# First heads of an attention and mixture-of-experts kernel: loads, mask rows, clears and gate weights rearranged, high parts of two heads copied by VectorE, noise loaded later

## Chip, cores and metric

The kernel runs on one core of one Trainium2 chip. The metric is the device time of one execution in microseconds; shown is the median of three runs, and a profiled execution with its own time.

## The reference, cut to what matters

Four sequences of 576 tokens, 8 heads of 64 columns each (32 heads in all), pass through attention with a block mask, then a routed mixture of 8 experts (top 2), then a dense MLP.

```python
scores = scale * np.matmul(q, k.transpose(0, 1, 3, 2))
mask = block_i >= block_j            # blocks of 64 positions
scores = np.where(mask, scores, -1000000000.0)
scores = scores - np.max(scores, axis=-1, keepdims=True)
attn = np.exp(scores)
attn = attn / (np.sum(attn, axis=-1, keepdims=True) + 1e-09)
x = np.matmul(attn, v)               # heads side by side: 2304 x 512
...
logits = x @ w_gate
noise_scale = np.log1p(np.exp(x @ w_noise))
noisy_logits = logits + noise_scale * noise
top2 = np.argpartition(-noisy_logits, 2, axis=1)[:, :2]
...                                  # experts: relu(x @ w1[e]) @ w2[e], weighted
...                                  # MLP: (h * clip(h + 3, 0, 6) / 6) @ w_out, h = x @ w_in
```

## The kernel before, in words

Everything is written out by hand: each engine has its own program (a block function for SyncE, GpSimd, ScalarE, VectorE and TensorE), and semaphores order them. An engine runs its program strictly in order, so a wait holds all that is written behind it. All loads and on-chip copies of the attention part are issued by SyncE (SP), in the order in which they stand.

The attention part goes over 32 heads h, in pairs for the loads. q and k of a head are split into a high part (rounded copy) and a low part (what is left). Four tiles hold them, in a ring of 5 heads: `q_aux` and `k_aux` have the high parts in rows 0 to 63, mask rows in rows 64 to 95 and one more row (96) that in `k_aux` is ones and in `q_aux` becomes the row maximum; `q_lh` and `k_hl` have low and high parts in their two halves.

What each engine does for the heads:

- SP: `load_qk(pair)` brings q (288 KB) and k twice (2 x 288 KB), `load_vt` and `load_v` bring v in two layouts, `copy_parts(h)` copies `k_hl` rows 0 to 63 to `k_aux` and `q_aux` rows 0 to 63 to `q_lh` rows 64 to 127 by two DMAs of 144 KB, once ScalarE has made the high parts (`hi_done`). It also loads the first four weight units of 512 KB (`load_w`, tile `stage`) and the noise (eight narrow DMAs, L399 and L402).
- ScalarE: `high_q(h)`, `high_k(h)` make the high parts (L617, L622); `max_row(h)` copies the row of maxima from PSUM to `q_aux` row 96 (L628, L629); `exps(h)` makes the exponentials (L638). Its order from head 3 on is high_q(h), max_row(h-3), high_k(h), exps(h-3).
- GpSimd: makes the mask rows in `ex` (L494 to L502), `ident` and the cleared `gates`, then `low_parts(h)` (L525, L530), after four heads some constants (`const_ready`), and later the splits of weight units.
- VectorE: clears the pads (L750 to L768), then per head five `row_max` (L777) on the five tiles of score maxima, `v_gates` (L784), `head_out`.
- TensorE: one loop over h from -2 to 31. Pass h does the matmuls of `maxima(h+2)` (L1036, five tiles, two on 288 columns for tile 4), `max_row(h+1)` (L1060), `scores(h+1)` (L1076, L1077) and `outputs(h)` (L1093). In every second pass it also does `v_gates` (L1048), which multiplies v with the gate weights. A pass is written below as pass -2, pass -1, pass 0 and so on.

After the last head come the routing (VectorE), the expert tiles and the MLP, which the change does not touch, but for the place where the noise is loaded.

Of the kernel before, what the change touches and what calls it, by code (L numbers as in the profile page):

```python
# [5 lines left out]
P = 128  # L6
# [9 lines left out]
def build_attention_moe(nc, q_t, k_t, v, v_t, w_gate, w_noise, noise, w1, w2, w_in, w_out, out):  # L16
# [3 lines left out]
    E = w_gate.shape[1]  # L20
# [29 lines left out]
    AUX = BLK  # L50

# [25 lines left out]
    with ExitStack() as ctx:  # L77
# [44 lines left out]
        gates = sb(att, "gates", [P, DC, WN], F32)  # L122
        negmax = [sb(att, f"negmax{i}", [P, FULL, MROW + 2], F32R) for i in range(2)]
# [77 lines left out]
        gate_loaded = sem("gate_loaded")  # L201
        noise_loaded = sem("noise_loaded")
        qk_loaded = [sem(f"qk_loaded{i}") for i in range(2)]
        v_loaded = [sem(f"v_loaded{i}") for i in range(2)]
# [75 lines left out]

        EXP_PARTS = [(0, 448), (448, 896), (896, 1408), (1408, 1600)]
# [7 lines left out]
        def st_view(h, n, lo, hi):  # L289

            at = EXP_PARTS[n][0]
            return bank[:, ST_BANK + (4 * h + n) % 3, lo - at:hi - at]

# [20 lines left out]
        def _(sp):  # L314
# [5 lines left out]
            def load_qk(pair):  # L320
                par = pair % 2
                if pair >= 2:
                    sp.wait_ge(lo_done, 4 * (pair - 1))
                src = [x[2 * pair:2 * pair + 2].rearrange("h d s -> d h s") for x in (q_t, k_t)]
# [37 lines left out]
            def load_w(n, src):  # L362
# [21 lines left out]
            with nc.allow_non_contiguous_dma(reason="narrow rows"):  # L384
                for i, src in enumerate((w_gate, w_noise)):
                    for h in range(2):
                        sp.dma_start(gates[h * DH:(h + 1) * DH, :, h * G2 + i * E:h * G2 + (i + 1) * E],
                                     src.rearrange("(c h p) e -> h p c e", h=2, p=DH)[h]).then_inc(gate_loaded, 16)
            copy_parts(0)
            copy_parts(1)  # L390
# [4 lines left out]
            sp.wait_ge(const_ready, 1)  # L395
            with nc.allow_non_contiguous_dma(reason="narrow rows"):
                nzv = nz[:].rearrange("p (b t) e -> p b t e", b=B)
                for b in range(B):
                    sp.dma_start(nzv[:, b, 0:FULL, :],  # L399
                                 noise[b * S:b * S + FULL * P, :].rearrange("(t p) e -> p t e", p=P)  # L400
                                 ).then_inc(noise_loaded, 16)
                    sp.dma_start(nzv[0:BLK, b, FULL, :], noise[b * S + FULL * P:(b + 1) * S, :]  # L402
                                 ).then_inc(noise_loaded, 16)

            for h in range(2, BH):
# [73 lines left out]
        def _(pool):  # L479
# [8 lines left out]
            def then(ins):  # L488
# [5 lines left out]
            then(g.memset(ex[0][0:32, 0:SP_], 1.0))  # L494
            then(g.affine_select(out=ex[0][0:32, 0:SP_], in_=ex[0][0:32, 0:SP_], compare_op=ALU.is_ge, fill=0.0,
                                 base=0, pattern=[[1, SP_]], channel_multiplier=-P))
            g.affine_select(out=ex[0][0:32, 0:SP_], in_=ex[0][0:32, 0:SP_], compare_op=ALU.is_ge, fill=0.0,
                            base=BLK - 1, pattern=[[-1, SP_]], channel_multiplier=P).then_inc(rows_made, 1)
            then(g.memset(ex[1][0:32, 0:SP_], NEG))
            then(g.affine_select(out=ex[1][0:32, 0:SP_], in_=ex[1][0:32, 0:SP_], compare_op=ALU.is_ge, fill=0.0,  # L500
                                 base=-BLK, pattern=[[1, SP_]], channel_multiplier=-P))
            g.affine_select(out=ex[1][0:32, 0:SP_], in_=ex[1][0:32, 0:SP_], compare_op=ALU.is_ge, fill=0.0,  # L502
                            base=P - 1, pattern=[[-1, SP_]], channel_multiplier=P).then_inc(rows_made, 1)
            then(g.memset(ident[:], 0.0))
            g.affine_select(out=ident[:], in_=ident[:], compare_op=ALU.not_equal, fill=1.0,
                            base=0, pattern=[[-1, P]], channel_multiplier=1).then_inc(ident_made, 1)
            g.memset(gates[:], 0.0).then_inc(gates_zeroed, 1)
# [98 lines left out]
        def _(act):  # L606
            a = nc.scalar
            act.wait_ge(ident_made, 1)
            a.activation(ident_r[:], ident[:], ACT.Copy).then_inc(ident_ready, 1)

            def high_q(h):

                par, i, r = h // 2 % 2, h % 2, h % RING
                act.wait_ge(qk_loaded[par], 48 * (h // 4) + 48)
# [25 lines left out]
            for h in range(3):  # L640
                high_q(h)
                high_k(h)
            for h in range(3, BH + 3):
# [103 lines left out]
        def _(dve):  # L747
            d = nc.vector

            d.memset(q_aux[0:DH, :, S:SP_].bitcast(F32), 0.0)  # L750
            d.memset(q_aux[MROW:MROW + 1, :, S:SP_].bitcast(F32), 0.0)
            d.memset(q_lh[:, :, S:SP_].bitcast(F32), 0.0)
            d.memset(k_hl[:, :, S:SP_].bitcast(F32), 0.0)
            d.memset(k_aux[0:DH, :, S:SP_].bitcast(F32), 0.0)
            d.memset(k_aux[MROW:MROW + 1, :, 0:S].bitcast(F32), 1.0)
            d.memset(k_aux[MROW:MROW + 1, :, S:SP_].bitcast(F32), 0.0)
            for i in range(2):
                d.memset(negmax[i][:].bitcast(F32), 0.0)
                d.memset(v_tr[i][:, S:SP_], 0.0)
                d.memset(v_aug[i][BLK:P, :, FULL, :], 0.0)  # L760
                d.memset(v_aug[i][0:BLK, :, FULL, DH:ON], 0.0)
                d.memset(v_aug[i][:, :, 0:FULL, DH:ON], 0.0)
                d.memset(v_all[i][:, 2 * NT * ON:], 0.0)
                d.memset(ex[i][:, EXC:EXW], 0.0).then_inc(pads_ready, 1)
            dve.wait_ge(pads_ready, 2)
            for i in range(2):
                d.memset(v_aug[i][:, :, 0:FULL, DH:DH + 1], 1.0)
                d.memset(v_aug[i][0:BLK, :, FULL, DH:DH + 1], 1.0).then_inc(pads_ready, 1)  # L768
            dve.wait_ge(pads_ready, 4)
# [40 lines left out]
            def maxima(h, before=None):  # L810
# [6 lines left out]
                row_max(h, 2, 0)  # L817
                row_max(h, 3, 1)
# [191 lines left out]
        def _(pe):  # L1010
# [8 lines left out]

            def maxima(h, tiles):  # L1020
# [32 lines left out]
            def max_row(h):  # L1053
# [3 lines left out]
                if h >= 1:  # L1057
                    pe.wait_ge(row_placed, h)
# [229 lines left out]
```

## Time and profile before

| | |
|---|---|
| median of 3 runs | 1246.09 us (1244.62 to 1247.55) |
| profiled execution, its own time | 1245.77 us |
| its span, first to last instruction | 1244.1 us |
| TensorE matmul busy | 1135.7 us (91%) |
| VectorE busy | 481.9 us (39%) |
| ScalarE busy | 407.2 us (33%) |
| GpSimd busy | 219.0 us (18%) |
| granted TensorE clock, mean | 0.967 |

The span is what the trace covers; the time of the execution is 1.7 us more. Busy time of an engine is the sum over its instructions. "Releaser" in the rows is what ended the idle time ahead of an instruction, inferred from semaphore events; for a wait on several semaphores it is the last by the profile, which can be the wrong one. Times in rows are from the span's start.

### The profile page before, as it was taken

The page shows a single profiled execution, that of the slowest core. Times are in us where ns is not written, and L with a number is a line of the kernel's source. Part 1 is how long each engine was busy: PE and PEld are TensorE (multiplying, and loading weights), DVE is VectorE, ACT ScalarE, POOL GpSimd, SP SyncE. Part 2 cuts the span into 40 slices and gives each one's busy share as a digit, 9 for nine tenths or more (in the row PEclk, how much of TensorE's full clock was granted, in tenths as well). Part 3 has the DMA queues.
Part 4 walks back from the last instruction along what each step waited for, and adds up shares of the span by engine and source line. Part 5 has one row for each costly group of instructions (what it writes and reads, how often), then busy time and mean ns, then how long its engine had stood idle before and what let it go on. Part 6 is the DMA issues. An engine that isn't in the chain of part 4 may idle for free.

```text
span 1244.1 us, 17886 instructions
## 1 busy us (share of the span) xinstructions
PE 1135.7 (91%) x6649; PEld 1040.7 (84%) x6650; DVE 481.9 (39%) x894; ACT 407.2 (33%) x755; POOL 219.0 (18%) x200
## 2 busy tenths in 40 slices
PE   2799999962699999999999999849999999999998
PEld 2699999952598989888898989649999999999997
DVE  3255555545234343434333333344333333333322
ACT  2355555530223232323333332323222222222322
POOL 5264646303301010101010101041001010100000
PEclk9999999986699999999999999959999999999999
DMA  8578876500634343434342524251011111010000
GB/s 209 117 177 193 211 175 154 134 20 4 221 118 152 116 150 124 152 110 152 126 157 104 194 96 139 94 169 35 17 43 35 43 34 42 20 39 0 26 1 26
DMA packets 82146, 128.38 MB, mean 103 GB/s; under 512 B 31712, under 2 KB 41008, under 8 KB 82096
## 3 DMA queue, kind: packets, MB, share of 16 engines
q1 hardware_dynamic: 73024, 95.96, 27.2%
q0 software_dynamic: 6768, 21.26, 5.7%
q10 hardware_dynamic: 2304, 10.49, 2.0%
q8 instruction: 32, 0.52, 0.2%
q14 instruction: 18, 0.15, 0.0%
HBM read 86.94 MB, written 30.49 MB: 94 GB/s over the span
## 4 chain that ended last, share of the span: by engine, by line
PE 89%; DVE 3%; DMA 3%; issue 1%; ACT 1%; POOL 1%; SPq 1%; POOLq 0%; ACTq 0%; DVEq 0%
PE bank L1018 23%; PE bank L1017 23%; PE bank L1016 23%; PE bank L1093 9%; PE bank L1036 3%; PE bank L1077 2%; PE bank L1076 2%; PE bank L1048 2%; PE bank L1156 1%; PE bank L1060 1%; PE bank L1213 1%; DMA xg<-x_rows,idx 1%; DMA gb<-y_slots,route_tok 1%; DMA k_raw<-in_k_t 1%; DVE xtl L912 1%
## 5 line engine op out<-in xcount | busy, mean ns | idle before, releaser
L987 DVE SCALAR_TENSOR_TENSOR gg<-tt,bank 128x384 f32<-128x384 f32 x96 | 53.1, 554 | 208.0 <-ACT tt L727 208.0
L777 DVE TENSOR_REDUCE negmax<-bank 128x1 fp32r<-128x576 f32 (+4 forms) x160 | 83.5, 541 | 129.7 <-PE bank L1036 129.7
L1093 PE MATMUL bank<-v_aug,ex 128*128 128x128 f32 x960 | 131.5, 280 | 0.0
L1093 PEld LDWEIGHTS bank<-v_aug,ex 128*128 128x128 f32 x960 | 124.0, 195 | 2.4
L727 ACT ACTIVATE tt<-bank 128x384 f32<-128x384 f32 x96 | 47.2, 492 | 235.7 <-PE bank L1018 235.7
L638 ACT ACTIVATE ex<-bank 128x448 f32<-128x448 f32 (+2 forms) x128 | 60.9, 502 | 81.5 <-PE bank L1077 81.5
L1036 PE MATMUL bank<-k_aux,q_aux 96*128 96x288 f32 (+2 forms) x192 | 61.0, 374 | 28.3 <-DMA q_lh<-q_aux 26.2
L931 DVE SCALAR_TENSOR_TENSOR ht0l<-bank,ht0h 128x320 fp32r<-128x320 f32 x64 | 30.8, 490 | 139.8 <-ACT ht0h L680 139.8
L1016 PE MATMUL bank<-xth,wa 128*128 128x320 f32 x256 | 80.2, 313 | 1.5 <-DVE xtl L912 1.5
L1017 PE MATMUL bank<-xtl,wa 128*128 128x320 f32 x256 | 80.0, 312 | 0.0
L1018 PE MATMUL bank<-xth,wa 128*128 128x320 f32 x256 | 79.8, 312 | 0.0
L1016 PE MATMUL bank<-xth,wb 128*128 128x320 f32 x256 | 79.1, 309 | 0.0
L1017 PE MATMUL bank<-xtl,wb 128*128 128x320 f32 x256 | 79.0, 309 | 0.0
L1018 PE MATMUL bank<-xth,wb 128*128 128x320 f32 x256 | 79.0, 309 | 0.0
L680 ACT ACTIVATE ht0h<-bank 128x320 fp32r<-128x320 f32 x64 | 27.3, 438 | 152.7 <-PE bank L1018 152.7
L931 DVE SCALAR_TENSOR_TENSOR ht1l<-bank,ht1h 128x320 fp32r<-128x320 f32 x64 | 31.4, 490 | 108.4 <-ACT ht1h L680 108.4
L680 ACT ACTIVATE ht1h<-bank 128x320 fp32r<-128x320 f32 x64 | 28.1, 438 | 135.0 <-PE bank L1018 135.0
L573 POOL DMA_DIRECT2D idx<-slot_token x9 | 5.3, 594 | 369.4 <-DVE xtl L912 352.4
L596 POOL DMA_INDIRECT ga<-y_slots,route_tok x18 | 18.1, 1005 | 295.4 <-DVE x L963 237.8
L1016 PE MATMUL bank<-x2t0h,wa 128*128 128x384 f32 x192 | 66.7, 347 | 1.5 <-DVE x2t0l L969 1.5
L1018 PE MATMUL bank<-x2t0h,wa 128*128 128x384 f32 x192 | 65.7, 342 | 0.0
L1017 PE MATMUL bank<-x2t0l,wa 128*128 128x384 f32 x192 | 65.6, 342 | 0.0
(188 smaller groups left out, 2904.1 us busy)
## 6 DMA issues: line engine op xcount, KB each, us to landing
stage<-in_moe_w SPq DMA_DIRECT2D x64, 512.0 KB, 3.4
y_slots<-zeros SPq DMA_DIRECT2D x40, 256.0 KB, 2.4
k_raw<-in_k_t SPq DMA_DIRECT2D x32, 288.0 KB, 5.2
y_slots<-ybuf ACTq DMA_DIRECT2D x8, 768.0 KB, 3.3
q_raw<-in_q_t SPq DMA_DIRECT2D x16, 288.0 KB, 4.0
v_tr<-in_v_t SPq DMA_DIRECT2D x16, 288.0 KB, 5.2
k_aux<-k_hl SPq DMA_DIRECT2D x32, 144.0 KB, 2.6
q_lh<-q_aux SPq DMA_DIRECT2D x32, 144.0 KB, 2.9
```

What stands on the lines that cost most here:

```text
L638: a.activation(ex[h % 2][:, lo:hi], st_view(h, n, lo, hi), ACT.Exp, scale=SCALE).then_inc(exp_done, 1)
L680: a.activation(ht[f % 2][0][:, i * HALF:(i + 1) * HALF], bank[:, 5 + (SUB + n) % 3, 0:HALF], ACT.Relu).then_inc(h_hi, 1)
L727: a.activation(tt[:], bank[:, 3 + f % 4, 0:T2], ACT.Relu, bias=0.5, scale=1.0 / 6.0).then_inc(relu_ready, 1)
L777: d.reduce_max(negmax[h % 2][:, at[0], at[1]:at[1] + 1], max_view(t), AX.X, negate=True).then_inc(max_done, 1)
L931: d.scalar_tensor_tensor(out=at[1], in0=bank[:, 5 + (SUB + n) % 3, 0:HALF], scalar=0.0, in1=at[0].bitcast(F32), op0=ALU.max, op1=ALU.subtr ...
L987: d.scalar_tensor_tensor(out=gg[f % 2][:], in0=tt[:], scalar=1.0, in1=bank[:, 3 + f % 4, 0:T2], op0=ALU.min, op1=ALU.mult).then_inc(g_read ...
L1016: t_.matmul(dst, ah, bh, start=start, stop=False)
L1017: t_.matmul(dst, ah, bl, start=False, stop=False)
L1018: return t_.matmul(dst, al, bh, start=False, stop=stop)
L1036: last = t_.matmul(view[:, c0:c1], q_aux[0:MROW, r, t * P:(t + 1) * P], k_aux[0:MROW, r, c0:c1], start=True, stop=True)
L1048: last = t_.matmul(flat[:, VG_AT + t * 2 * G2:VG_AT + t * 2 * G2 + WN], v_tr[pair % 2][:, t * P:(t + 1) * P], gates[:, pair % DC, :], star ...
L1093: last = t_.matmul(bank[:, O_BANK + i, t * ON:t * ON + WN], ex[h % 2][:, at:at + P], v_all[pair % 2][:, v_at:v_at + WN], start=c == 0, sto ...
```

## The change

1. The loads of pair 0 are split by head (6 DMAs of 144 KB instead of 3 of 288 KB), with a semaphore for each head (`head_loaded`).
2. The mask rows and the extra row are made together in two scratch tiles of 33 rows: VectorE fills them (`head_lg` and `xo` are used as scratch), GpSimd cuts the bands with four selects. For heads 0 and 1 VectorE copies them into `q_aux` and `k_aux` (`mask_rows`); for ring places 2 to 4 six DMAs of 33 rows do (`rows_sent`). Before, two DMAs wrote rows 64 to 95 of all five places, and VectorE cleared or filled row 96 of all.
3. For heads 0 and 1 VectorE also makes the copies of the high parts, straight from the loaded q and k (`high_copies`), in place of `copy_parts(0)` and `copy_parts(1)` by DMA.
4. VectorE clears only the q pads and `negmax` first; the other pads (`other_pads`) come between the maxima of tile 0 and tile 1 of head 0.
5. The gate weights come in one DMA (32 KB, joined and laid out on the host side by a transpose), and VectorE places them in `gates`, at the end of `other_pads`. TensorE's first `v_gates` moves behind the last tile of `maxima(0)` and waits for it.
6. The noise loads go from before `copy_parts(2)` to the pass h = 10 of SP's loop.
7. ScalarE makes `ident_r` after the first head's high parts, not first.

```diff
+                if pair == 0:
+                    for h in range(2):
+                        sp.dma_start(q_raw[0][:, h, :], q_t[h]).then_inc(head_loaded[h], 16)
+                        for at in (slice(0, DH), slice(DH, P)):
+                            sp.dma_start(k_raw[0][at, h, :], k_t[h]).then_inc(head_loaded[h], 16)
+                    return
...
             load_qk(0)
-            sp.wait_ge(rows_made, 1)
-            sp.dma_start(q_aux[AUX:AUX + 32, :, :].bitcast(F32), ex[0][0:32, 0:SP_].unsqueeze(1).to_broadcast(
-                [32, RING, SP_])).then_inc(rows_placed, 16)
+            sp.dma_start(gate_raw[:], w_gates).then_inc(gate_loaded, 16)
+            load_vt(0)
+            load_qk(1)
+            load_v(0)
             sp.wait_ge(rows_made, 2)
-            sp.dma_start(k_aux[AUX:AUX + 32, :, :].bitcast(F32), ex[1][0:32, 0:SP_].unsqueeze(1).to_broadcast(
-                [32, RING, SP_])).then_inc(rows_placed, 16)
-            load_qk(1)
-            load_vt(0)
-            load_v(0)
-            sp.wait_ge(gates_zeroed, 1)
...
-            copy_parts(0)
-            copy_parts(1)
+            for r in range(EARLY, RING):
+                for dst, src in zip((q_aux, k_aux), mask_src):
+                    sp.dma_start(dst[AUX:MROW + 1, r, :].bitcast(F32), src).then_inc(rows_sent, 16)
             load_vt(1)
             load_v(1)
             for u in range(STG):
                 load_w((u, u, True), w_src(0, u))
-            sp.wait_ge(const_ready, 1)
...
+                if h == 10:
+                    load_noise()
...
+            pool.wait_ge(rows_zeroed, 2)
...
+            def mask_rows(r):
+                for n, dst in enumerate((q_aux, k_aux)):
+                    dve.wait_ge(rows_made, n + 1)
+                    d.tensor_tensor(dst[AUX:MROW + 1, r, :], mask_src[n], mask_src[n], ALU.max).then_inc(rows_placed, 1)
+            def high_copies(h):
+                wait_loaded(dve, h)
+                for dst, src in ((k_aux[0:DH, h, 0:S], k_raw[0][0:DH, h, :]), (q_lh[DH:P, h, 0:S], q_raw[0][:, h, :])):
+                    d.tensor_tensor(dst, src, src, ALU.max).then_inc(early_high, 1)
...
+            dve.wait_ge(pads_ready, 2)
+            for h in range(EARLY):
+                mask_rows(h)
+                high_copies(h)
...
                 row_max(h, 2, 0)
+                if h == 0:
+                    other_pads()
                 row_max(h, 3, 1)
...
                     if t == 4:
-                        pe.wait_ge(copied[r], 32 * (h // RING) + 32)
+                        pe.wait_ge(hi_done, 2 * h + 1)
+                        if h < EARLY:
+                            pe.wait_ge(rows_placed, 2 * h + 2)
+                            pe.wait_ge(early_high, 2 * h + 1)
+                        else:
+                            pe.wait_ge(copied[r], 32 * copies(h))
+                        if h == EARLY:
+                            pe.wait_ge(rows_sent, 32 * (RING - EARLY))
```

SyncE, from the loads of pair 1 to the copies of head 2. Before (v_aug is the tile of v, nz that of the noise):

```order
L387 DMA gates<-in_moe_w_noise 64x4x8 x2
L350 DMA k_aux<-k_hl 64x576 [waits hi_done]
L351 DMA q_lh<-q_aux 64x576
L350 DMA k_aux<-k_hl 64x576 [waits hi_done]
L351 DMA q_lh<-q_aux 64x576
L332 DMA v_tr<-in_v_t 128x576
L339 DMA v_aug<-in_v 128x4x64 x2
L342 DMA v_aug<-in_v 64x2x64
L370 DMA stage<-in_moe_w 128x1024 x4
L399 DMA nz<-in_moe_noise 128x4x8 [waits const_ready]
L402 DMA nz<-in_moe_noise 64x8
```

And after the change (head_lg and xo are the scratch of the mask rows; one pair of the three that read alike is shown):

```order
L366 DMA v_aug<-in_v 128x4x64 x2
L369 DMA v_aug<-in_v 64x2x64
L408 DMA q_aux<-head_lg 33x640 [waits rows_made]
L408 DMA k_aux<-xo 33x640
...
L359 DMA v_tr<-in_v_t 128x576
L366 DMA v_aug<-in_v 128x4x64 x2
L369 DMA v_aug<-in_v 64x2x64
L397 DMA stage<-in_moe_w 128x1024 x4
L377 DMA k_aux<-k_hl 64x576 [waits hi_done]
L378 DMA q_lh<-q_aux 64x576
L352 DMA q_raw<-in_q_t 64x2x576 [waits early_high,lo_done]
```

The copies of heads 0 and 1 and the noise no longer stand ahead of head 2's copies; head 2's copies and the loads of pair 2 stand right behind the four weight units.

VectorE, from its first instruction to the first maximum, after the change (before, 25 clears stood there, and nothing else):

```order
L789 MEMSET head_lg 32x640
L790 MEMSET head_lg 1x576
L791 MEMSET head_lg 1x64
...
L792 MEMSET q_aux 64x5x64
L794 MEMSET negmax 128x392 x2
L779 TENSOR_TENSOR q_aux<-head_lg 33x640 [waits rows_made,pads_ready]
L779 TENSOR_TENSOR k_aux<-xo 33x640 [waits rows_made]
L786 TENSOR_TENSOR k_aux<-k_raw 64x576 [waits head_loaded0]
L786 TENSOR_TENSOR q_lh<-q_raw 64x576
...
L786 TENSOR_TENSOR k_aux<-k_raw 64x576 [waits head_loaded1]
L786 TENSOR_TENSOR q_lh<-q_raw 64x576
L829 TENSOR_REDUCE negmax<-bank 128x1 [waits max_ready] x4
```

Eight copies now stand ahead of the first maximum, and the remaining clears behind its fourth.

TensorE, its first matmuls, before:

```order
L1036 MATMUL bank<-k_aux,q_aux 128x288 [waits rows_placed,copied0,pads_ready,ident_ready]
L1036 MATMUL bank<-k_aux,q_aux 128x288
L1036 MATMUL bank<-k_aux,q_aux 128x512 [waits max_done]
L1036 MATMUL bank<-k_aux,q_aux 128x384 [waits max_done]
L1036 MATMUL bank<-k_aux,q_aux 128x128
L1048 MATMUL bank<-gates,v_tr 128x128 [waits gate_loaded,max_done,vt_loaded0]
L1048 MATMUL bank<-gates,v_tr 128x128 x4
L1036 MATMUL bank<-k_aux,q_aux 128x256 [waits max_done]
```

and after:

```order
L1101 MATMUL bank<-k_aux,q_aux 128x288 [waits rows_placed,early_high,hi_done,pads_ready]
L1101 MATMUL bank<-k_aux,q_aux 128x288
L1101 MATMUL bank<-k_aux,q_aux 128x512 [waits max_done]
L1101 MATMUL bank<-k_aux,q_aux 128x384 [waits max_done]
L1101 MATMUL bank<-k_aux,q_aux 128x128
L1101 MATMUL bank<-k_aux,q_aux 128x256 [waits max_done]
L1113 MATMUL bank<-gates,v_tr 128x128 [waits gate_placed,max_done,vt_loaded0]
L1113 MATMUL bank<-gates,v_tr 128x128 x4
```

The first matmul no longer waits for a DMA copy, and the gate matmuls stand last in the pass.

## Rows read from the trace of the kernel before

**Rows 1.** Chain of work that ended last, start us, us, what; 19 to 47 us

```profile
19.64 0.83 PE bank L1036 x2
...
26.54 0.82 PE bank L1036 x2
...
29.67 1.42 POOL k_hl L530
32.02 0.38 SPq L399
...
36.57 0.60 SPq L350
...
39.80 0.85 PE bank L1036 x2
...
44.35 2.17 issue
46.52 0.66 PE bank L1076
```

**Rows 2.** Timeline of TensorE: start us, busy us, instruction, waits ahead of it

```profile
23.02 2.47 PE L1048 MATMUL bank<-gates,v_tr 128*128 128x128 f32 x10 [0.40 <-issue]
...
32.78 0.42 PE L1077 MATMUL bank<-q_aux,k_aux 97*128 97x192 f32 x1
...
54.37 0.51 PE L1036 MATMUL bank<-k_aux,q_aux 96*128 96x288 f32 x2
...
107.35 1.28 PE L1048 MATMUL bank<-gates,v_tr 128*128 128x128 f32 x10
...
110.37 0.51 PE L1036 MATMUL bank<-k_aux,q_aux 96*128 96x288 f32 x2
```

**Rows 3.** Timeline of SyncE's queue, DMA issues

```profile
12.73 3.53 SPq L387 DMA_DIRECT2D gates<-in_moe_w_noise  x2
...
98.79 0.51 SPq L350 DMA_DIRECT2D k_aux<-k_hl  x1
```

**Rows 4.** Timeline of ScalarE, head 4's high part

```profile
44.90 0.68 ACT L617 ACTIVATE q_aux<-q_raw 64x576 fp32r<-64x576 f32 x1 [11.22 <-DMA k_raw<-in_k_t]
```

**Rows 5.** Windows: length, busy (count) by engine, granted clock, DMA share, GB/s

```profile
0.00:10.00 10.00, 0.00 (x0) 0.01 (x1) 6.91 (x26) 3.75 (x7) 6.45 (x14) 1.00 0.79 164
10.00:20.00 10.00, 0.36 (x1) 0.39 (x2) 0.00 (x0) 2.09 (x4) 7.59 (x7) 1.00 1.02 206
...
24.00:28.00 4.00, 3.12 (x14) 2.67 (x13) 1.26 (x3) 0.00 (x0) 0.00 (x0) 1.00 1.00 400
```

**Rows 6.** Groups of VectorE's instructions by line and shape: busy us, mean ns

```profile
L922 DVE TENSOR_TENSOR wa<-stage,wa 128x1024 fp32r<-128x1024 f32 x32 | 39.3, 1227 | 14.2 <-ACT wa L672 14.2
...
L755 DVE MEMSET k_aux<- 1x2880 f32 x1 | 2.5, 2458 | 0.6 <-issue 0.6
...
L753 DVE MEMSET k_hl<- 128x320 f32 x1 | 0.3, 325 | 0.0
```

**Rows 7.** Timeline of GpSimd, two of the four selects

```profile
1.61 0.71 POOL L495 TENSOR_SCALAR_AFFINE_SELECT ex<-ex 32x640 f32<-32x640 f32 x1
...
2.39 0.71 POOL L497 TENSOR_SCALAR_AFFINE_SELECT ex<-ex 32x640 f32<-32x640 f32 x1
```

**Rows 8.** DMA issues from 0 to 3.2 us: KB each, us from issue to landing

```profile
k_raw<-in_k_t SPq DMA_DIRECT2D x2, 288.0 KB, 5.0
```

**Rows 9.** Timeline of VectorE, the maxima of head 0

```profile
20.58 0.76 DVE L777 TENSOR_REDUCE negmax<-bank 128x1 fp32r<-128x576 f32 x1 [11.24 <-PE bank L1036]
...
22.22 1.35 DVE L777 TENSOR_REDUCE negmax<-bank 128x1 fp32r<-128x512 f32 x3 [0.89 <-PE bank L1036]
25.74 0.42 DVE L777 TENSOR_REDUCE negmax<-bank 128x1 fp32r<-128x256 f32 x1 [2.16 <-PE bank L1036]
26.08 0.31 DVE L784 COPY v_aug<-bank 128x160 f32<-128x160 f32 x1
```

**Rows 10.** Tile q_lh from 95 to 115 us, its copies by DMA

```profile
DMA to landing us min/median/max: 2.5/3.7/4.1
```

More of the change, by code:

```diff
@@ L13, with build_attention_moe @@
 AX = mybir.AxisListType
-def build_attention_moe(nc, q_t, k_t, v, v_t, w_gate, w_noise, noise, w1, w2, w_in, w_out, out):
+def build_attention_moe(nc, q_t, k_t, v, v_t, w_gates, noise, w1, w2, w_in, w_out, out):
     BH, DH, S = q_t.shape
     N, D = out.shape
-    E = w_gate.shape[1]
+    E = noise.shape[1]
     F = w1.shape[2]
@@ L50, in build_attention_moe @@
     AUX = BLK
+    EARLY = 2
     TM = 640
@@ L201, in build_attention_moe @@
         gate_loaded = sem("gate_loaded")
+        gate_placed = sem("gate_placed")
+        early_high = sem("early_high")
+        rows_sent = sem("rows_sent")
+        rows_zeroed = sem("rows_zeroed")
         noise_loaded = sem("noise_loaded")
         qk_loaded = [sem(f"qk_loaded{i}") for i in range(2)]
+        head_loaded = [sem(f"head_loaded{i}") for i in range(2)]
         v_loaded = [sem(f"v_loaded{i}") for i in range(2)]
@@ L394, in _, with load_noise @@
                 load_w((u, u, True), w_src(0, u))
-            sp.wait_ge(const_ready, 1)
[L396 to L403, printed above, removed]
+            def load_noise():
+                sp.wait_ge(const_ready, 1)
+                with nc.allow_non_contiguous_dma(reason="narrow rows"):
+                    nzv = nz[:].rearrange("p (b t) e -> p b t e", b=B)
+                    for b in range(B):
+                        sp.dma_start(nzv[:, b, 0:FULL, :],
+                                     noise[b * S:b * S + FULL * P, :].rearrange("(t p) e -> p t e", p=P)
+                                     ).then_inc(noise_loaded, 16)
+                        sp.dma_start(nzv[0:BLK, b, FULL, :], noise[b * S + FULL * P:(b + 1) * S, :]
+                                     ).then_inc(noise_loaded, 16)
             for h in range(2, BH):
@@ new lines, in _, with other_pads @@
+            d.memset(q_aux[0:DH, :, S:SP_].bitcast(F32), 0.0)
+            for i in range(2):
+                d.memset(negmax[i][:].bitcast(F32), 0.0).then_inc(pads_ready, 1)
+            dve.wait_ge(pads_ready, 2)
+            for h in range(EARLY):
+                mask_rows(h)
+                high_copies(h)
+            def other_pads():
+                d.memset(q_lh[:, :, S:SP_].bitcast(F32), 0.0)
+                d.memset(k_hl[:, :, S:SP_].bitcast(F32), 0.0)
+                d.memset(k_aux[0:DH, :, S:SP_].bitcast(F32), 0.0)
+                for i in range(2):
+                    d.memset(v_tr[i][:, S:SP_], 0.0)
+                    d.memset(v_aug[i][BLK:P, :, FULL, :], 0.0)
+                    d.memset(v_aug[i][0:BLK, :, FULL, DH:ON], 0.0)
+                    d.memset(v_aug[i][:, :, 0:FULL, DH:ON], 0.0)
+                    d.memset(v_all[i][:, 2 * NT * ON:], 0.0)
+                    d.memset(ex[i][:, EXC:EXW], 0.0).then_inc(pads_ready, 1)
+                dve.wait_ge(pads_ready, 4)
+                for i in range(2):
+                    d.memset(v_aug[i][:, :, 0:FULL, DH:DH + 1], 1.0)
+                    d.memset(v_aug[i][0:BLK, :, FULL, DH:DH + 1], 1.0).then_inc(pads_ready, 1)
+                dve.wait_ge(pads_ready, 6)
+                dve.wait_ge(gates_zeroed, 1)
+                dve.wait_ge(gate_loaded, 16)
+                for h in range(2):
+                    rows = slice(h * DH, (h + 1) * DH)
+                    d.tensor_copy(gates[rows, :, h * G2:(h + 1) * G2], gate_raw[rows]).then_inc(gate_placed, 1)
@@ L1018, in three, with copies @@
                 return t_.matmul(dst, al, bh, start=False, stop=stop)
+            def copies(h):
+                return h // RING + (h % RING >= EARLY)
             def maxima(h, tiles):
```

78 lines of the change are left out of this document (40 added, 38 removed).

## Prediction
> **What bounds the kernel now.** I read the chain of waits first. TensorE starts the first maxima at 19.64 us, pass -1 at 26.54 and pass 0 at 39.80 [rows 1]; pass -1 had ended at 33.2 [rows 2]. The reader is to see that between 33.2 and 39.8 TensorE has no work: head 2's copies were issued at 36.57 only, behind 4.55 us of noise issues (32.02 to 36.57), which had waited for GpSimd's constants, which stood behind head 3's low part [rows 1]. Then comes a hole of 2.17 us ahead of the first scores of pass 0 [rows 1]. The row says "issue", but the scores wait for ScalarE's row of maxima, and ScalarE made head 4's high part at 44.90, after 11.22 us of waiting for the loads of pair 2 [rows 4]; 1.62 us later the scores began. Those loads too stood behind the noise.
>
> The timeline of TensorE comes second. Pass 1 starts at 54.37 and pass 9 at 110.37 [rows 2]: 56.0 us for four pairs of passes, 14.0 a pair, without a gap. From 54.37 on TensorE sets the pace, and whatever the change wins is what pass 1 starts earlier. Before that TensorE is also slow: the ten gate matmuls take 2.47 us at 23.02 and 1.28 at 107.35 [rows 2], with 1.00 granted early as well, by the row of the windows from 24 to 28 us [rows 5]. I take the durations as the better witness: the lower level, 1.2 GHz, early and 2.4 GHz later. The change of level fell inside pass 0: it took 14.57 us, 2.17 of them idle, so 12.4 of work, against some 7.5 for such a pass later (half of a pair's 14.0, and 0.5 for the gate matmuls that every second pass has).
>
> The windows come third: 164 GB/s in the first 10 us, 206 in the next 10, 400 while the weight units land [rows 5]. The DMA engines are full nearly all the way to 28 us. This is the resource to watch next.
>
> **The sum, step by step.**
>
> *First matmul.* VectorE now fills the scratch rows. A clear costs 0.325 us for 320 elements and 2.458 for 2880 [rows 6], so 0.59 for 640, 0.54 for 576 and 0.11 for 64: two sets are 2.5 us, from 1.05 to 3.6. Four selects follow on GpSimd, 0.78 apart (1.61 to 2.39) [rows 7]: the q rows are made at 5.2, the k rows at 6.75. VectorE's pads and `negmax` (0.33 + 2 x 0.39) lie under that. The copies are VectorE tensor-tensor instructions: no such row of this size exists. 1227 ns for 1024 elements [rows 6] gives 0.77 for 640 and 0.69 for 576. So k rows 7.5, `k_aux` 8.2, first matmul at 8.3, 11.3 us earlier than 19.64. Head 0's loads are half of what landed 5.0 us after an issue of 0.9 to 2.4 [rows 8], so about 5.3: they are not what ends last. The eight small clears and the DMA copies taken out cost nothing elsewhere; removing 576 KB of copies and 305 KB of mask rows helps the DMA (below).
>
> *Head 0's maxima.* They stand behind VectorE's second set of copies (0.69 + 2 x 0.77 + 2 x 0.69 after 8.2), so the first runs from 11.8 to 12.6, where it had been at 20.58 to 21.34 [rows 9]: 8.75 us earlier. 2.5 us of the gain are given back here. The next three end at 14.8 (before 23.57) [rows 9].
>
> *Clears and gates.* `other_pads` is 2.8 us of clears (3 x 0.33 and 2 x 0.91), four tiny ones (0.25) and two small copies with their waits (about 0.4, taken like the 0.31 us copy [rows 9]): to 18.2. Then the maximum of tile 1 (0.42), so TensorE's gate matmuls run from 18.7 to 21.2, VectorE's copy to 21.5 [rows 2, 9]. Pass -1 starts at 21.6 against 26.54: 4.9 us earlier. The cover of these 3.4 us was VectorE's idle time before the first matmul; it is gone, and they now lie on the path. GpSimd's low parts of head 0 (2 x 1.42 [rows 1] after 8.0) are done by 11 and stay hidden.
>
> *Pass -1* took 6.65 us to its end at 33.2 [rows 2]. It ends at 28.25.
>
> *Head 2's copies.* Ahead of them in SP's order: 5.59 MB (5,455 KB). Before, 6.48 MB had landed by 28.5, the sum of the windows. The 0.89 MB less, at 206 GB/s, is 4.3 us: 24.2. The copies take 1.4 more: 25.6. They are in time for 28.25, so the 6.6 us hole closes; bound of this step 0 to 3 us late.
>
> *Pair 2's loads*, 0.885 MB behind them: 4.3 us more, 29.9, with landing about 30.3. Head 4's high part then, and 1.62 us later the scores of pass 0 can go: 31.95 at the earliest. TensorE reaches them 4.55 us after the start of the pass at the lower level (39.80 to 44.35 [rows 1]), at 32.8, or in 2.3 at the higher, at 30.6. So the 2.17 us hole is covered or shrinks to at most 1.4.
>
> *Rest of pass 0.* From scores to pass 1 it took 7.85 us (46.52 to 54.37 [rows 1, 2]), with the clock rising some 4 us in; at the higher level throughout 5.3 (of the 4.9 us by which the pass exceeds 7.5, the 4.55 us ahead of the hole hold 2.3, which leaves 2.6 to take off). In the new order passes -1 and 0 follow without a hole, so I expect the rise at about the scores. Pass 1 starts between 37.2 (loads bind, full clock) and 40.65 (as late a rise as before); I take 38.5. **15.9 us earlier** than 54.37, gain bounds 13.7 to 17.2.
>
> The Trainium skill (TensorE: Matmul & The Clock Gate, Part 1) says that the array has just these two rates, and comes to the full one once it has lately been kept busy. The sum of durations above agrees on the two levels. By that rule the hole at 33.2 cost its own length and a later rise as well, and the gain goes to the upper of my bounds.
>
> *Noise at h = 10.* Eight issues, 4.55 us of SP's time. Copies of a head are issued long before they are used: those of head 11 at 98.79 [rows 3], landed 2.5 to 4.1 later [rows 10], used at 110.37 [rows 2]. 7.5 us of slack hide it; cost 0. Without it: up to 4.55.
>
> Profiled execution: 1245.77 - 15.9 = 1229.9 us, span 1228.2. Its own time lies 0.3 under the median of 1246.09, which is nothing beside the bounds.
>
> **Rivals.**
>
> *A. The clock rises as late as before* (12.4 us of work in pass 0). For it: 5 us of nearly closed work before 33.2 and 4.55 after 39.8 did not bring the rise before. Pass 1 at 40.65, gain 13.7: 1232.1. Chance 0.20.
>
> *B. The DMA queue sets the pace.* If the 6.77 MB up to pair 2's loads go at 206 GB/s throughout, from 2.4, they land at 35.3; scores at 37.0, pass 1 at 42.3 to 44.9, gain 10.8: 1235.0. Against it: the 400 GB/s row. The Trainium skill (DMA: Bandwidth & Descriptors, Queues, rings and completion order) says that each DMA engine takes the descriptors of a ring in order, so that copies issued behind 2 MB of weights wait for them however small they are. Chance 0.15.
>
> *C. The noise loads stall SP amid the heads, and the kernel is slower.* Two gate loads of 256 narrow pieces each held SP for 3.53 us [rows 3], with full DMA queues as they are in the middle of the attention part; the noise has 2,304 such pieces, so 15.9 us at that rate. Less 7.5 slack, 8.4 come back: 1238.3. It turns to slower only if SP is held over 7.5 + 15.9 = 23.4 us, say 25: 1245.77 + 1.6 = 1247.4. Chance of the first 0.03, of slower 0.02.
>
> *D. The change doesn't do what it says*: VectorE's eight copies and the clears behind them move the start of pass -1 hardly at all, for instance if VectorE and GpSimd hinder each other, and the copies of head 2 are late. Gain 0 to 2: 1245. Nothing in the rows shows such hindering. Chance 0.02.
>
> *E. More than the sum*: VectorE's steps overlap and the clock is up in pass -1, gain 18 to 19: 1227. Chance 0.06.
>
> **Numbers.** The forecast itself, gain 14.5 to 17.5, has 0.52: 1229.9 us. The range has to hold A and most of B and E: 1226 to 1237; it leaves out C, D and the slow end of B. The measurement tells 0.2% (2.5 us) from no change. All cases but slower C and D are faster by more: faster 0.96, same 0.02, slower 0.02.
>
> **What would show it.** In the new profile: first matmul at 8 to 9 us; first maximum at about 12; gate matmuls starting at 18 to 19.5; pass -1 at 21 to 22.5; no hole of over 1 us ahead of pass 0; head 4's high part at 30 to 32; pass 1 at 37 to 41; 56.0 us for the four pairs after it, the noise pass included; routing and experts as long as before. A first matmul after 10, a wait of TensorE for head 2's copies, or a gap near the noise loads would prove a step wrong.

## The result, and the profile after

The changed kernel runs in 1237.57 us (median of 7, 1232.44 to 1239.68) against 1245.06 for the kernel before (7 runs): 7.5 us or 0.6% less by the medians. The ratio is 0.9925 (95% interval 0.9903 to 0.9946), 0.75%, which is what the means give (1236.04 against 1245.36, 9.3 us): three of the seven times lie at 1232.4 to 1233.2, the other four at 1237.6 to 1239.7. I had forecast 15.9 us; by the medians less than half of it came, by the means some 60%, and 1237.57 lies 0.6 above the top of my range. The profiled execution took 1238.39 us, so it is of the upper four; its span is 1236.7, which is 7.4 less than before, and it is these 7.4 us that are explained below.

The chain of waits of the changed kernel (start us, us, what) shows the first 28 us, where before GpSimd, SP and DMA stood (pieces called "issue", of 0.04 us and less, are left out between the lines):

```profile
7.66 0.82 DVE k_aux L779
8.52 0.75 DVE k_aux L786
9.30 0.75 DVE q_lh L786
10.08 1.91 DVE q_aux L779
11.99 1.94 DVE k_aux L779
13.97 1.85 DVE k_aux L786
15.85 1.84 DVE q_lh L786
17.72 0.77 DVE negmax L829
...
24.79 2.49 PE bank L1113 x10
...
27.78 0.83 PE bank L1101 x2
```

The same two kinds of VectorE instruction take 0.75 to 0.82 us for head 0 and 1.84 to 1.94 for head 1. The timeline of GpSimd tells what began in between: the low parts.

```profile
9.31 2.00 POOL L550 TENSOR_TENSOR q_lh<-q_raw,q_aux 64x576 fp32r<-64x576 f32 x1
11.38 1.87 POOL L555 TENSOR_TENSOR k_hl<-k_raw,k_hl 64x576 fp32r<-64x576 f32 x1
13.33 1.87 POOL L550 TENSOR_TENSOR q_lh<-q_raw,q_aux 64x576 fp32r<-64x576 f32 x1
15.28 1.80 POOL L555 TENSOR_TENSOR k_hl<-k_raw,k_hl 64x576 fp32r<-64x576 f32 x1
```

They too are longer than alone (1.42 in [rows 1]), and again short (1.40 at 19.02) once VectorE has finished its copies. The timeline of TensorE (start us, busy us, instruction, wait ahead) answers to [rows 2]:

```profile
9.41 0.82 PE L1101 MATMUL bank<-k_aux,q_aux 96*128 96x288 f32 x2 [9.41 <-DVE k_aux L786]
18.53 1.22 PE L1101 MATMUL bank<-k_aux,q_aux 96*128 96x512 f32 x3 [8.30 <-DVE negmax L829]
...
34.18 0.73 PE L1101 MATMUL bank<-k_aux,q_aux 96*128 96x288 f32 x2
...
43.36 0.51 PE L1101 MATMUL bank<-k_aux,q_aux 96*128 96x288 f32 x2
...
107.95 0.94 PE L1164 MATMUL bank<-v_aug,ex 128*128 128x128 f32 x6 [1.31 <-DMA v_aug<-in_v]
```

TensorE starts 10.2 us earlier than before and then waits 8.3 us for the first maximum. Pass -1 starts at 27.78, 1.2 us *later* than the 26.54 of [rows 1]. Pass 0 starts at 34.18, without the hole before it, and pass 1 at 43.36: 11.0 us earlier than 54.37. From there the gain shrinks:

| us | before | after | gain |
|---|---|---|---|
| first matmul | 19.64 | 9.41 | 10.2 |
| pass -1 | 26.54 | 27.78 | -1.2 |
| pass 0 | 39.80 | 34.18 | 5.6 |
| pass 1 | 54.37 | 43.36 | 11.0 |
| first matmul of the routing | 275.52 | 266.09 | 9.4 |
| first matmul of the experts | 327.14 | 318.63 | 8.5 |
| end of the span | 1244.1 | 1236.7 | 7.4 |

1.6 us go between pass 1 and the routing. SP's timeline shows the noise loads, and what they push:

```profile
85.78 0.60 SPq L419 DMA_DIRECT2D nz<-in_moe_noise  x1
...
92.33 0.60 SPq L377 DMA_DIRECT2D k_aux<-k_hl  x1
...
99.37 0.99 SPq L366 DMA_DIRECT2D v_aug<-in_v  x2
```

The eight issues hold SP for 6.5 us, not 4.55. All that follows is bunched, v's loads for two passes later are issued at 99.37 and land up to 7.5 us after issue, and TensorE waits for them 1.31 us before 107.95. The last 2 us go in parts that the change does not touch. 0.9 of them go between the routing and the experts, where the second half of the routing's table matmuls takes 4.42 us instead of 2.67, at the lower clock. Before:

```profile
296.05 2.67 PE L1148 MATMUL bank<-col_hot,row_tok 128*80 128x256 f32 x21 [1.36 <-DVE col_hot L895]
```

After:

```profile
286.63 4.42 PE L1219 MATMUL bank<-col_hot,row_tok 128*80 128x256 f32 x21 [1.22 <-DVE col_hot L949]
```

Another 0.5 goes in the first expert tile, where the clock comes up later. Of the 0.6 behind it, 0.3 stands in TensorE's wait for VectorE ahead of the MLP (16.0 us against 15.7); the rest has no place that I found.

The windows of one 4 us stretch, begun 2.0 us behind the first expert matmul, show the clock in the first expert tile (length, busy times of the five rows PE to POOL with their counts, granted clock, DMA share, GB/s). Before:

```profile
329.14:333.14 4.00, 4.00 (x20) 4.00 (x20) 0.49 (x1) 0.47 (x2) 1.50 (x2) 0.65 0.07 6
```

After:

```profile
320.63:324.63 4.00, 4.00 (x16) 4.00 (x16) 0.49 (x1) 0.44 (x1) 1.59 (x2) 0.50 0.08 14
```

TensorE is busy throughout in both, with 20 matmuls at a mean clock of 0.65 and 16 at 0.50, the lower level.

### The profile page after: what moved, and what is told of

Same layout as the page of the kernel before. It is cut to its first block, busy times and chain, and to the rows that moved or that the text cites. A ratio compares the mean times of both kernels' runs of the same rounds, so it can differ in the third digit from the quotient of the medians.

```text
span 1236.7 us, 17946 instructions
## 1 busy us (share of the span) xinstructions
PE 1135.5 (92%) x6649; PEld 1040.7 (84%) x6650; DVE 493.3 (40%) x907; ACT 407.1 (33%) x755; POOL 220.3 (18%) x198
## 4 chain that ended last, share of the span: by engine, by line
PE 90%; DVE 5%; DMA 3%; issue 1%; ACT 1%; POOL 1%; POOLq 0%; SPq 0%; ACTq 0%; DVEq 0%
PE bank L1072 23%; PE bank L1071 23%; PE bank L1070 23%; PE bank L1164 9%; PE bank L1101 3%; PE bank L1148 2%; PE bank L1147 2%; PE bank L1113 2%; PE bank L1227 1%; PE bank L1284 1%; PE bank L1127 1%; DMA xg<-x_rows,idx 1%; DMA gb<-y_slots,route_tok 1%; DMA v_aug<-in_v 1%; DVE xtl L966 1%
```

## Experiments

Twelve runs, told in the order in which they ran but for the second repeat, which was the last. "Pass 1" is the start of that pass in the profile, "routing" the start of the rank matmul, the first matmul of the routing.

**The changed kernel again.** No edit, two more profiles.

> The changed kernel once more, with a profile of its own, because its seven times stand in two groups: 1232.4 to 1233.2 (3 runs) and 1237.6 to 1239.7 (4 runs), some 5 us apart, and the profile is of the upper group. Theory P (the groups come from the clock of TensorE, which rises or falls at another moment in parts that the change does not touch): up to 250 us this profile is the same within 1 us (first matmul 9.4, pass -1 at 27.8, pass 1 at 43.4), and a profile of the lower group would differ in the granted clock of a stretch behind the attention part. Theory Q (the groups come from the first 45 us, where VectorE and GpSimd hinder each other by chance): a profile of the lower group has pass 1 some 4 us earlier, at about 39. The times again fall in both groups.

Measured: 1236.28 us (1233.45 to 1239.52, 6 runs), ratio 0.9926 (0.9909 to 0.9943). Pass -1 at 27.77, pass 1 at 42.68, the wait for v 1.3 us, span 1235.4. The first 28 us repeat to 0.02 us, so theory Q (VectorE and GpSimd hinder each other more in some executions) has no support; the times now spread instead of standing in two groups.

> The changed kernel a third time, for one more profile, since its times spread over 1232.4 to 1239.7 and both profiles so far are of the upper half (1237.1 and 1238.4). If this one falls in the lower half: theory P (clock in parts that the change does not touch) has the same start of pass 1 (42.7 to 43.4) and the same wait of 1.3 us for v, and a tail after the attention part that is 3 to 5 us shorter; theory Q has pass 1 under 40; theory R (the noise loads cost a different amount each time) has no wait for v. If it falls in the upper half, the question stays open.

Measured last: 1236.04 us (1234.1 to 1237.22), ratio 0.9938 (0.9921 to 0.9955); profile of 1235.46: pass -1 at 27.76, pass 1 at 42.93, wait for v 1.6, expert tiles from 317.25. Of the 2.9 us by which its span is under the first profile's, 0.4 stand at pass 1 (0.2 of which the longer wait for v takes back), 1.1 come between the routing and the first expert matmul, 1.5 behind that. Between 320 and 325 us the granted clock is 0.97 here and 0.54 in the first profile. That fits theory P in kind. No profile of an execution of 1233 was had, so what makes those is open.

**GpSimd waits for VectorE's early copies.**

```diff
+            pool.wait_ge(early_high, 2 * EARLY)
             for h in range(4):
                 low_parts(h)
```

> GpSimd starts the low parts only when VectorE's early copies are done. Theory 1 (a VectorE instruction with two SBUF inputs and a GpSimd instruction that reads SBUF exclude each other, which is why VectorE's copies of head 1 took 1.8 to 2.0 us instead of 0.75 to 0.82): the four copies of head 1 take 0.75 to 0.82 each, the first maximum of head 0 starts at about 13.4 instead of 17.7, pass -1 at about 23.5 instead of 27.8, GpSimd's low parts take 1.4 instead of 1.8 to 2.0, and the time is some 4 us less than the changed kernel's. Theory 2 (VectorE is slowed by something else, such as the DMA traffic that writes the same tiles): the copies stay at 1.8 to 2.0, and the time is the same.

Measured: 1233.45 us (1232.98 to 1236.78), ratio 0.9911 (0.9895 to 0.9927). VectorE's timeline, head 1's copies and the first maximum, and further down the gate weights:

```profile
10.08 0.82 DVE L780 TENSOR_TENSOR q_aux<-head_lg 33x640 fp32r<-33x640 f32 x1
10.82 0.82 DVE L780 TENSOR_TENSOR k_aux<-xo 33x640 fp32r<-33x640 f32 x1
11.68 0.75 DVE L787 TENSOR_TENSOR k_aux<-k_raw 64x576 fp32r<-64x576 f32 x1
12.46 0.75 DVE L787 TENSOR_TENSOR q_lh<-q_raw 64x576 fp32r<-64x576 f32 x1
13.24 0.76 DVE L830 TENSOR_REDUCE negmax<-bank 128x1 fp32r<-128x576 f32 x1
...
19.35 1.56 DVE L822 COPY gates<-gate_raw 64x64 f32<-64x64 f32 x2
```

GpSimd's first low part, behind them:

```profile
13.36 1.40 POOL L550 TENSOR_TENSOR q_lh<-q_raw,q_aux 64x576 fp32r<-64x576 f32 x1 [4.13 <-issue]
```

The same DMAs, the same tiles, and the copies are back at 0.75 to 0.82: theory 1. The first maximum is 4.5 us earlier, GpSimd's low parts take 1.40. The two gate copies, which had been 0.41 us with GpSimd idle, now fall beside its work and take 1.56, so pass -1 gains 3.3 us (24.45), not 4.5. Pass 1 at 39.89, span 1231.3.

**The noise back in its old place** (in the changed kernel, ahead of the loop over heads).

```diff
+            load_noise()
             for h in range(2, BH):
                 copy_parts(h)
...
-                if h == 10:
-                    load_noise()
```

> The noise loads back where they were, ahead of head 2's copies; all else as changed. Theory 1 (most of the gain comes from freeing head 2's copies of the noise and of the constants before it): SP waits for the constants until about 33.2, issues noise until 37.8, head 2's copies land at about 41, pass 0 starts at 41 instead of 34.2, and the hole ahead of its scores is back (loads of pair 2 issued at 39, landed at 45, scores at 47): pass 1 at about 54.5 as in the kernel before, time 1245, no gain left of the change. Theory 2 (the earlier first matmul is worth something by itself): time under 1242.

Measured: 1246.09 us (12 runs), ratio 1.0007 (0.9998 to 1.0016). TensorE's timeline:

```profile
27.78 0.82 PE L1100 MATMUL bank<-k_aux,q_aux 96*128 96x288 f32 x2 [0.51 <-DVE v_aug L835]
...
41.03 0.82 PE L1100 MATMUL bank<-k_aux,q_aux 96*128 96x288 f32 x2 [6.64 <-issue]
...
47.38 0.41 PE L1146 MATMUL bank<-q_lh,k_hl 128*128 128x384 f32 x1 [1.83 <-issue]
...
50.11 2.34 PE L1112 MATMUL bank<-gates,v_tr 128*128 128x128 f32 x10
...
54.27 0.52 PE L1100 MATMUL bank<-k_aux,q_aux 96*128 96x288 f32 x2
```

Both holes are back (a wait on several semaphores is again told as "issue"), pass 1 is where it was before the change, and all the gain is gone, although TensorE started at 9.42. Theory 1, to 0.25 us. The rows also show the clock: behind the hole of 1.83 us the first scores take 0.41 us (full speed), and the gate matmuls 2.7 us later take 2.34 and not 1.28. The granted clock is 1.00 from 46 to 48 us, 0.77 in the next 2 us and 0.50 from 50 to 52, so here it fell behind a hole, with TensorE at work again.

**The noise at head 28.**

```diff
-                if h == 10:
+                if h == 28:
                     load_noise()
```

> The noise loads at head 28 instead of head 10, where the DMA engines carried 49 to 64 GB/s less by the windows of both kernels. Theory 1 (the noise loads cost 1.3 us, TensorE's only wait between pass 1 and the end of the attention part, for v at 106.6): that wait is gone, the last pass ends 1.3 to 1.6 us earlier, time 1.3 us less. Theory 2 (the wait for v comes from the queue being full anyway): the wait stays near 106 and the time is the same within 0.5 us.

Measured: 1233.04 us (1231.82 to 1233.65), ratio 0.9904 (0.9888 to 0.9919). No wait of TensorE from pass 1 to the routing: 221.18 us between them against 222.73 in the changed kernel and 221.15 before. v's loads are issued at 97.99 and land in 5.4 to 5.5 us. So head 10 costs 1.6 us by the profile. The medians differ by more (3 to 4.5 us); the second table matmuls take 2.67 us here, and more of the difference I can't place.

**ScalarE copies head 1's high parts** (base: noise at 28).

```diff
                 mask_rows(h)
-                high_copies(h)
+                if h == 0:
+                    high_copies(h)
...
+                if h == 1:
+                    for dst, src in ((k_aux[0:DH, h, 0:S], k_raw[0][0:DH, h, :]),
+                                     (q_lh[DH:P, h, 0:S], q_raw[0][:, h, :])):
+                        a.activation(dst, src, ACT.Copy).then_inc(act_high, 1)
...
+            pool.wait_ge(rows_placed, 2 * EARLY)
```

> Noise at head 28 as in the run before; ScalarE instead of VectorE copies the high parts of head 1, and GpSimd waits with the low parts until VectorE has placed the mask rows. Theory 1 (mutual exclusion of VectorE and GpSimd put the hold on the first maximum): the first maximum starts at about 11.7 instead of 17.7, pass -1 at about 22.9 instead of 27.8. Then a new bound shows: the loads of pair 2, behind the four weight units, land at about 32.8 as in the run with GpSimd waiting (ScalarE's high part of head 4 started there), so pass 0, from 29.3, waits for its scores until 34.6: a wait of 0.7 to 1.5 us ahead of them, and pass 1 starts at 39.5 to 40 instead of 43.3. Span 1226.5 to 1228 against 1230.2. Theory 2 (no DMA bound): pass 1 at about 38.4.

Measured: 1231.85 us (1230.36 to 1233.34), ratio 0.9893 (0.9877 to 0.9909), span 1228.7. First maximum at 11.68, pass -1 at 22.88, and then the new bound, in the timelines of ScalarE and TensorE:

```profile
32.64 0.68 ACT L642 ACTIVATE q_aux<-q_raw 64x576 fp32r<-64x576 f32 x1 [2.67 <-DMA k_raw<-in_k_t]
```

```profile
34.26 0.41 PE L1155 MATMUL bank<-q_lh,k_hl 128*128 128x384 f32 x1 [0.69 <-issue]
```

1.62 us from ScalarE's start to the scores, as before the change (44.90 to 46.52 in [rows 4] and [rows 1]). Pass 1 at 39.52: pass -1 had won 4.9 us, pass 1 keeps 3.7. The span was 0.7 over what I expected.

**The same, weight units behind the loads of pair 2.**

```diff
-            for u in range(STG):
-                load_w((u, u, True), w_src(0, u))
...
+                if h == 2:
+                    for u in range(STG):
+                        load_w((u, u, True), w_src(0, u))
```

> The same with the four weight units (2 MB) issued behind the loads of pair 2 instead of ahead of head 2's copies. Theory 1: the loads of pair 2 land by 27, pass 0 has no wait, pass 1 starts at 38 to 38.6, about 1.5 us earlier than without this edit. Theory 2 (the loads of pair 2 were not what the scores waited for): the same start of pass 1 within 0.3 us.

Measured: 1228.09 us (1227.57 to 1228.64), ratio 0.986 (0.9844 to 0.9876), span 1226.0. ScalarE's high part of head 4 at 29.85 without a wait, no hole before the scores, pass 1 at 37.91: 1.6 us for the place of 2 MB in a queue.

**The same, clears split around the maximum of tile 1.**

```diff
                 if h == 0:
-                    other_pads()
+                    gates_first()
                 row_max(h, 3, 1)
+                if h == 0:
+                    other_pads()
```

> The same again, and VectorE does only the clears of v_tr and the gate weights ahead of the maximum of tile 1, the other 2.6 us of clears behind it, while TensorE does the gate matmuls. Expected if the clears lie on the path, as the prediction had them: pass -1 starts about 2.2 us earlier, at 20.5 to 21, and pass 1 at 36 to 36.6. If they do not: no change against the run without this edit.

Measured: 1225.04 us (1224.44 to 1226.97), ratio 0.9837 (0.9823 to 0.9851), span 1222.9. Gate matmuls at 16.96 instead of 19.90, pass -1 at 20.31 instead of 22.88, pass 1 at 35.94 instead of 37.91. The clears did lie on the path.

**One-input copies** (changed kernel, noise at 28).

```diff
-                    d.tensor_tensor(dst, src, src, ALU.max).then_inc(early_high, 1)
+                    d.tensor_copy(dst, src).then_inc(early_high, 1)
```

> Noise at head 28; VectorE makes the high copies of heads 0 and 1 by a copy (one input) instead of a maximum of the source with itself (two inputs from SBUF). Theory 1 (VectorE and GpSimd also exclude each other where VectorE copies float32 from SBUF to SBUF, as the two copies of gate weights, which took 1.56 us beside GpSimd's work and 0.41 without it, suggest): head 0's two copies take under 0.5 each instead of 0.75, those of head 1 1.4 to 1.6 each instead of 1.85, the first maximum starts 1 to 1.5 us earlier than 17.7. Theory 2 (only two inputs exclude GpSimd): head 1's copies take under 0.5 each, and the first maximum starts at about 14.5.

Measured: 1232.73 us (1232.38 to 1233.5), ratio 0.9898 (0.9882 to 0.9914), the same as the two-input form. VectorE's timeline:

```profile
8.52 0.45 DVE L786 CAST k_aux<-k_raw 64x576 fp32r<-64x576 f32 x1
9.00 0.75 DVE L786 CAST q_lh<-q_raw 64x576 fp32r<-64x576 f32 x1
...
13.66 1.55 DVE L786 CAST k_aux<-k_raw 64x576 fp32r<-64x576 f32 x1
15.24 1.54 DVE L786 CAST q_lh<-q_raw 64x576 fp32r<-64x576 f32 x1
```

Alone such a copy takes 0.45 us; beside GpSimd's low parts 1.55. The 1.1 us is the same surcharge that the two-input form pays (0.75 to 1.85): the exclusion does not ask how many inputs VectorE reads here. The second copy took 0.75 beside a GpSimd clear (8.70, 0.74 us instead of 0.52), which the two-input form had not disturbed. The first maximum came 0.9 us earlier (16.81), a little short of theory 1's 1 to 1.5. By the profiles pass 1 came 1.7 us earlier (41.55 against 43.26), and yet the span is 0.5 us longer (1230.7 against 1230.2): the gain was lost behind the start of the routing, in parts that neither edit touches.

**The kernel before, with only the noise moved to head 28.**

> The kernel before, with only the noise loads moved, to head 28. Theory 1 (the noise move is nearly all of the gain, and the rest of the change buys nothing, since pass -1 starts at 27.8 in the changed kernel and at 26.5 before): pass -1 at 26.5, head 2's copies issued by 25 and landed by 30, pass 0 at 33.0, ahead of the changed kernel's 34.2; the loads of pair 2 land at about 34, so its scores wait for them for 0 to 1 us; pass 1 at 42 to 42.5, time 1231 to 1234, no slower than the changed kernel with the noise at head 28 (1233.0). Theory 2 (the earlier first matmul counts): over 1236.

Measured: 1237.1 us (1233.0 to 1237.69, 6 runs: two about 1233.4, four about 1237.3), ratio 0.9925 (0.9909 to 0.994). TensorE's timeline in the profiled execution (1237.11):

```profile
33.10 0.78 PE L1040 MATMUL bank<-k_aux,q_aux 96*128 96x288 f32 x2
...
35.49 0.48 PE L1040 MATMUL bank<-k_aux,q_aux 96*128 96x512 f32 x1
35.81 0.83 PE L1097 MATMUL bank<-v_aug,ex 128*128 128x128 f32 x6
39.29 0.66 PE L1080 MATMUL bank<-q_lh,k_hl 128*128 128x384 f32 x1 [2.65 <-issue]
...
43.48 2.34 PE L1052 MATMUL bank<-gates,v_tr 128*128 128x128 f32 x10
47.56 0.51 PE L1040 MATMUL bank<-k_aux,q_aux 96*128 96x288 f32 x2
```

The first hole is gone with this edit alone. The second is there: ScalarE's high part of head 4 started at 37.67, as the loads of pair 2 landed later than my 34. And it cost more than its length, as the windows show (length, busy times of the five rows PE to POOL, then the granted clock, DMA share and GB/s):

```profile
36.00:38.00 2.00, 0.65 (x6) 0.45 (x5) 0.69 (x1) 0.33 (x1) 0.00 (x0) 1.00 0.68 142
38.00:40.00 2.00, 0.71 (x2) 0.74 (x3) 0.00 (x0) 1.84 (x4) 1.40 (x1) 0.72 0.04 14
40.00:42.00 2.00, 2.00 (x9) 1.91 (x9) 0.75 (x2) 0.54 (x1) 1.40 (x1) 0.50 0.47 101
```

By the durations the clock had come up at about 35.3 (0.48 us for 512 columns at 35.49, where pass -1 has 0.80); the hole ran from 36.6 to 39.3, and in it the clock fell to 1.2 GHz. Pass 1 started at 47.56, not at 42 to 42.5, and the time is 3 us over what I expected.

**The same with the noise at head 10.**

> The same, the noise at head 10, where the change has it. Expected: as the run with head 28, plus a wait of 1 to 2 us for v near 106 us; time 1 to 4 us over that run, like the pair of changed kernels. If the noise at head 10 costs nothing by itself: the same time as at head 28 within 0.5 us.

Measured: 1238.46 us (1234.93 to 1243.87, 11 runs), ratio 0.9951 (0.9935 to 0.9967); in the profiled execution (1235.68) the same hole was shorter, and the clock stayed:

```profile
37.51 0.41 PE L1080 MATMUL bank<-q_lh,k_hl 128*128 128x384 f32 x1 [1.21 <-issue]
...
42.77 0.51 PE L1040 MATMUL bank<-k_aux,q_aux 96*128 96x288 f32 x2
```

A hole of 1.21 us against one of 2.65 goes with 4.8 us at pass 1: 0.25 stood at pass -1 already, 1.4 are its own length, and some 3.1 come by the clock. The wait for v is here too (1.3 us; 222.6 from pass 1 to the routing). This profile is one of the faster of the eleven; none was taken of an execution over 1240, so what made those is open.

**The last version: ScalarE copies head 1's mask rows too, VectorE copies head 0's high parts with one input** (on top of the split clears).

> The version with the split clears, and further: ScalarE copies head 1's mask rows as well, VectorE copies head 0's high parts by one-input copies, GpSimd waits for those alone. Expected if VectorE's program up to the first maxima is still what ends last: first matmul at about 9.1, first maximum at 10.0 instead of 11.7, pass -1 at about 18.7 instead of 20.3, pass 1 at 34.3 to 34.8, span 1221 to 1222. If GpSimd's low parts or ScalarE now end last: pass -1 at 20 or later.

Measured: 1223.82 us (1223.75 to 1224.4), ratio 0.983 (0.9817 to 0.9843), span 1222.2: 20.7 us under the kernel before, run beside it on the same chip, the fastest of all. First matmul at 9.12, pass -1 at 18.41, pass 1 at 34.02. VectorE's program still ended last, as expected: a little better at pass 1, and the span 0.2 over.

## Why the prediction was right or wrong

*What bounds the kernel* held: the noise issues ahead of head 2's copies made the hole before pass 0, and from pass 1 on TensorE set the pace. Putting the noise back took the whole gain away (1.0007); moving nothing but the noise gave 0.9951.

*First matmul*: 8.3 forecast, 9.41 measured. VectorE's clears had the lengths that I gave them, but gaps between them, which I had left out, brought their end from 3.6 to 4.02; three selects took 0.71, and the fourth 1.19 us beside VectorE's copy of the q rows (itself 1.35 instead of 0.82). The two engines hindered each other here already.

*Head 0's maxima*: this is the step that failed. I put the four copies of head 1 at 2.9 us and the first maximum at 11.8; they took 7.6, and it came at 17.7. I had left GpSimd's low parts out of it, as "hidden". With GpSimd waiting the copies took 3.2 and the maximum came at 13.24. I had the mechanism in rival D and dropped it with "nothing in the rows shows such hindering": but I had looked at no row of the kernel before in which the two engines were at such work together, so the absence of the row was no evidence. One GpSimd instruction (1.4 us) on top of each copy would have been the estimate to make: 4 x 1.4 = 5.6 us more, and 4.7 came.

The Trainium skill (SBUF — State Buffer, SBUF: two separate sides) says that VectorE and GpSimd share one pair of ports under an exclusive lock, taken by a VectorE instruction with two SBUF inputs against a GpSimd instruction that reads SBUF, and by a VectorE instruction in its two-port mode, which a float32 copy from SBUF to SBUF can take, against any. These runs agree with which pairs of instructions meet: two inputs beside low parts (1.85 instead of 0.75), one-input float32 copies beside low parts (1.55 instead of 0.45), and one-input copies beside a GpSimd clear, which two inputs had left alone. They do not agree that the one waits for the whole of the other: a copy and a low part, 0.75 and 1.40 alone, come every 1.9 us together and not every 2.15. Here the measured price decides.

*Clears and gates*: 14.8 to 18.2 forecast, 3.4 us; measured 20.72 to 24.25, 3.5. The mechanism and size held, and splitting them gave 2.6 us at pass -1. So pass -1 started at 27.78 and not at 21.6, 6.2 us late: 1.1 from the first matmul, 4.7 from the copies, 0.4 from small steps.

*Pass -1* took 6.4 us against 6.65. *Head 2's copies* never held TensorE.

*Pair 2's loads*: forecast landed at 30.3; in two runs in which ScalarE waited for them it started at 32.64 and 32.84. My 30.3 was some 2.4 us too early, inside the step of 0 to 3 that I had allowed for the copies ahead of them. In the changed kernel this bound lay hidden under the late pass 0, and showed once that was early.

*Pass 0* took 9.2 us from 34.18; I had about 10.2. By the durations the clock rose 2 to 4 us into it in the three profiles of the changed kernel, as I had expected from two passes without a hole, and 12 us into it before the change (5 us behind the scores, where the prediction reads 4). *Pass 1* thus at 43.36 instead of 38.5: the gain there was 11.0 us, not 15.9.

*Noise at h = 10*: cost forecast 0, measured 1.6 us (rival C's mechanism, small). I had counted the slack of the head copies. What ended last were v's loads, with much less slack, and not SP's time alone but the bunching of the loads behind it.

*Behind the attention part* I had forecast nothing. 2.0 us of the profile's loss lies there, 1.4 of them where the clock was lower than before, 0.6 without a cause shown.

So the sum is: 15.9 - 4.9 (pass 1) - 1.6 (noise) - 2.0 (tail) = 7.4. The forecast of faster was right, and so was the noise as its main reason; the earlier first matmul, which I had as 11.3 us with 2.5 given back, was given back whole and more. What the rest of the change brings is not settled: 0.9904 against 0.9925 with the noise at 28, 0.9925 against 0.9951 with it at 10, and both pairs of intervals overlap. It issues the loads of pair 2 4.6 us earlier than the kernel with only the noise moved (20.41 against 25.02), which takes the hole ahead of the scores away, and with it the fall of the clock that the profile of the noise at 28 shows; but where that hole was short, in the profile with the noise at 10, pass 1 came at 42.77, no later than in the changed kernel (42.68 to 43.36). No run changes the place of these loads alone in the kernel before.

## What to carry to other kernels

A start made earlier on one engine is worth what the *next* engine in the chain can do with it: read where the second instruction of the chain stands, not the first. Before giving VectorE copies that overlap GpSimd's elementwise work, price each with one GpSimd instruction on top, or give them to ScalarE (idle for 14.5 us here). And the order of a DMA queue is a schedule: narrow loads that nobody needs, and bulk weights, belong behind what the next pass waits for and in a stretch with slack for *every* later load, not only for the next.

## What the runs showed of the hardware

- VectorE's copies within SBUF and GpSimd's low parts hinder each other: 0.75 to 0.82 us instructions took 1.84 to 2.02, GpSimd's 1.40 took 1.79 to 2.00, and both were back at once when the other had finished. ScalarE's copies of the same width, beside both, were not touched (0.67).
- TensorE's clock fell to 1.2 GHz in a hole of 2.65 us that began some 1.3 us after it had come up, and it fell some 1.7 us behind a hole of 1.83 us, at about whose start it had come up (the run with the noise in its old place). It stayed at 2.4 GHz through and behind holes of 1.21 and 0.69 us. The first fall made some 3 us on top of the hole. Early in a trace the windows say 1.00 where the durations show the lower level; after the first fall they say 0.50.
- The second half of the table matmuls ran at the lower level in all four profiles of the changed order with the noise at head 10 (4.1 to 4.4 us) and in none of the other ten (2.7). Why was not settled.
